# Complex linear attention and two expert layers: transposed queries and keys laid out by chunk, time and head

**Profiler page.** The page is one execution under the profiler, slowest core; times in us unless marked ns, Lnnn a source line. Parts: engine busy times, 40 slices in busy tenths (PEclk is TensorE's granted clock), DMA queues, the critical chain, the costliest instruction groups (busy, mean ns, idle before and its releaser), DMA issues. The chain is left out here.

```text
span 1115.8 us, 15383 instructions
## 1 busy us (share of the span) xinstructions
PE 864.5 (77%) x5628; PEld 761.8 (68%) x5628; DVE 632.6 (57%) x1203; ACT 473.6 (42%) x828; POOL 72.1 (6%) x95
## 2 busy tenths in 40 slices
PE   0123389993233899964699997699999999999998
PEld 0123379992133899932599997588888888888887
DVE  5999956679999455406667775343333333333332
ACT  5667555436765423223356554333323332232322
POOL 1000000000000000000224232000000000000000
PEclk9866589995665899987699999699999999999999
DMA  3222032122210011174685641200101000000000
GB/s 106 85 85 65 21 100 51 44 64 87 85 64 22 22 44 43 34 262 152 203 305 193 223 167 37 85 1 1 58 1 57 0 29 29 1 29 1 29 1 29
DMA packets 43307, 81.24 MB, mean 73 GB/s; under 512 B 6978, under 2 KB 26714, under 8 KB 42976
## 3 DMA queue, kind: packets, MB, share of 16 engines
q1 hardware_dynamic: 36192, 64.71, 17.2%
q0 software_dynamic: 3712, 10.81, 3.5%
q10 hardware_dynamic: 3328, 4.72, 1.5%
HBM read 68.19 MB, written 12.91 MB: 73 GB/s over the span
## 5 line engine op out<-in xcount | busy, mean ns | idle before, releaser
L550 PE MATMUL banks<-attention 128*96 128x128 f32 x384 | 80.4, 399 | 189.4 <-ACT attention L269 131.8
L1490 PE MATMUL banks<-dense_xT,w_even 128*128 128x512 f32 x864 | 215.9, 395 | 1.4 <-DVE dense_xT L1389 1.4
L1412 DVE TENSOR_TENSOR leaky<-low,banks 128x512 f32<-128x512 f32 x96 | 66.0, 688 | 257.4 <-ACT low L1452 257.4
L1503 PE MATMUL banks<-dense_hT,w_out_split 128*128 128x512 f32 x864 | 211.6, 389 | 0.0
L550 PEld LDWEIGHTS banks<-attention 128*96 128x96 f32 x384 | 70.1, 190 | 199.3 <-ACT attention L269 140.6
L1490 PEld LDWEIGHTS banks<-dense_xT,w_even 128*128 128x128 f32 x864 | 163.0, 190 | 35.6 <-DVE dense_xT L1389 1.8
L1503 PEld LDWEIGHTS banks<-dense_hT,w_out_split 128*128 128x128 f32 x864 | 162.0, 188 | 34.6 <-DVE dense_hT L1415 0.8
L1452 ACT ACTIVATE low<-banks 128x512 f32<-128x512 f32 x96 | 57.4, 598 | 272.6 <-PE banks L1490 272.6
L601 PE MATMUL banks<-attention 96*96 96x96 f32 x512 | 85.9, 249 | 0.2
L603 PE MATMUL banks<-attention 96*96 96x96 f32 x512 | 85.2, 248 | 0.0
L436 DVE TENSOR_TENSOR attention<-attention 128x192 f32<-128x192 f32 x190 | 67.7, 356 | 4.9
(11 more groups left out here) (179 smaller groups left out, 1321.1 us busy)
## 6 DMA issues: line engine op xcount, KB each, us to landing
w_raw_even<-in_moe_w SPq DMA_DIRECT2D x8, 1536.0 KB, 7.0
w_raw_odd<-in_moe_w SPq DMA_DIRECT2D x8, 1536.0 KB, 9.6
attention<-in_a_re SPq DMA_DIRECT2D x16, 288.0 KB, 3.0
attention<-in_a_im SPq DMA_DIRECT2D x16, 288.0 KB, 3.3
attention<-in_v POOLq DMA_DIRECT2D x16, 288.0 KB, 4.9
attention<-in_k SPq DMA_DIRECT2D x16, 288.0 KB, 3.7
attention<-in_q SPq DMA_DIRECT2D x16, 288.0 KB, 4.2
x_rows<-attention ACTq DMA_DIRECT2D x16, 288.0 KB, 2.7
```

The costliest lines, as they stand in the source:

```text
L550: ins = nc.tensor.transpose(psT[n % 4][:D2, i * P:(i + 1) * P], tile[:, (j % NB) * TPB + i].rearrange("p c d -> p (c d)"), ident)
L1412: nc.vector.tensor_tensor(act_h[:, g % 3], low[:, g % 3], psH[g % 3], ALU.max).then_inc(s_act, 1)
L1490: ins = nc.tensor.matmul(psH[g % 3], W_in[:, a, k, f * P:(f + 1) * P], xT[:, n % 2, b, k], start=(k == 0 and (a, b) == SPLIT[0]), stop=(k ...
L1503: ins = nc.tensor.matmul(psO[m], W_out[:, a, f, m * P:(m + 1) * P], hT[:, g % HR, b], start=(f == 0 and (a, b) == SPLIT[0]), stop=(f == KF ...
```

**Starting point.**

- median of 3 runs: 1118.57 us (1115.63 to 1119.63)
- the profiled execution, its own time: 1117.43 us
- its span in the profile: 1115.8 us
- PE busy (matmul): 864.5 us, 77%
- PEld busy (weight load, overlaps PE): 761.8 us, 68%
- DVE (VectorE) busy: 632.6 us, 57%
- ACT (ScalarE) busy: 473.6 us, 42%

**Reference program.**

```python
# attention: B=4, H=8, S=768, D=48; a is scaled to a magnitude below 1
for t in range(S):
    S_re, S_im = ar * S_re - ai * S_im, ar * S_im + ai * S_re      # ar, ai: (B, H, D, 1) at step t
    S_re += einsum('bhd,bhe->bhde', k[:, :, t], v[:, :, t])
    y[:, :, t] = einsum('bhd,bhde->bhe', q[:, :, t], S_re)
x = y as 3072 rows of 384
x = x + gate * relu(x @ w1[e]) @ w2[e]     # for rows with x @ w_skip > 0, e the best of 8 experts
out = leaky(x @ w_in) @ w_out              # 384 -> 2048 -> 384, leaky(h) = max(0.01 h, h)
```

**Modification.**

`QT` and `KT` keep their size and their logical index (head, chunk, time), but in memory the order becomes chunk, time, head: the 16 heads of one time step lie next to each other. A head's 96 columns of a chunk, contiguous before, are then 96 words with a step of 16 words (64 bytes). ScalarE's copy writes in the order chunk, time, head, and reads PSUM in the same order; the count and size of all instructions stay.

```diff
-    QT = mem("q_transposed", NH * S)[:D2].rearrange("p (h c l) -> p h c l", h=NH, c=NC)
-    KT = mem("k_transposed", NH * S)[:D2].rearrange("p (h c l) -> p h c l", h=NH, c=NC)
-    QTn, KTn = (t.rearrange("p h c l -> p (h c) l") for t in (QT, KT))
+
+    QT = mem("q_transposed", NH * S)[:D2].rearrange("p (c l h) -> p h c l", h=NH, c=NC)
+    KT = mem("k_transposed", NH * S)[:D2].rearrange("p (c l h) -> p h c l", h=NH, c=NC)
...
-                    out = (QTn if j < NB else KTn)[:, :, l0:l0 + TPB]
-                    src = psT[n % 4][:D2].rearrange("p (l n) -> p n l", l=TPB)
+                    out = (QT if j < NB else KT)[:, :, :, l0:l0 + TPB].rearrange("p h c l -> p c l h")
+                    src = psT[n % 4][:D2].rearrange("p (l h c) -> p c l h", l=TPB, c=NC)
                     nc.scalar.copy(out, src).then_inc(s_ev, 1)
```

**Effect.** Change in run time: +7.7%.

| | before | after |
|---|---|---|
| median, us | 1119.1 (1115.63 to 1119.91, 4 runs) | 1205.6 (1199.91 to 1207.2, 4 runs) |
| span of the profiled execution, us | 1115.8 | 1204.9 |
| first chunk loop, start of the first record of line 569 to start of the last of line 603, us | 100.6 | 146.0 |
| second chunk loop, the same, us | 100.6 | 141.5 |
| between the loops, us | 120.8 | 121.0 |

The kernel became slower: the ratio is 1.0773, 95% interval 1.0755 to 1.0790. The two chunk loops grew by 45.4 and 40.9 us, 86.3 of the 89.1 us by which the span grew; what makes the queries and keys, and all that follows the loops, kept its time within 2 us. Of the runs told here one, the highest with only the keys changed (1174.89 us), was in a slower state and is left out of its ratio.

What follows compares the result with a forecast made beforehand. The prediction took TensorE to bound the chunk loops: doubling the fetch of 1248 records adds 105 us, idle moments hide perhaps 10, so about +95 gives 1213 us. It predicted 1210 us, range 1115 to 1250.

Steps and rivals of the forecast that it cites:

- The loops are bound by TensorE, so what its records cost is paid in full.: Chunk loops: TensorE bounds, 40.00 of 40 us busy, at 84 and 83 ns a record, so its fetch is on the path.
- ScalarE's copies, with runs of 16 words in place of 4, change nothing.: Making queries and keys: copies at 585 ns each stand beside a busier VectorE, so any gain or loss is off the path.
- A stepped fetch comes at about half the pace, for either operand.: TensorE's fetch in the loops: separate words 64 bytes apart come at about half of one element per 0.87 ns, an estimate.
- All 1248 records pay 84 ns, 105 us in all.: Chunk loops: 512 scores, 224 transposes and 512 queries against the state all step 64 bytes; doubling adds 105 us.
- About 10 us of idle time hide a part.: Ends of the chunk loops: idle moments hide perhaps 10 of the 105 us, leaving about +95.
- The sum, 1213 us, and the forecast of 1210: Whole kernel: about +95 us gives 1213 us; predicted 1210, with 0.60 for slower.
- The strongest way to the other side: an fp32 element is fetched slowly enough for a step to cost nothing.: TensorE's fetch: at one element per 0.87 ns a step is free, time stays about 1118 us; 0.33 for the same.

**Why the prediction was right.**

The main cause of the loss is the fetch of TensorE. With the step of 16 words a record of 96 columns in a matmul that reads queries or keys takes some 160 to 171 ns in place of 84, in loops where TensorE hardly waits for anything; the two loops grew by 45.4 and 40.9 us, and the kernel went from 1119.1 to 1205.6 us.

- *The loops are bound by TensorE, so what its records cost is paid in full.* Right but for about 2 us a loop that waits had already cost, told below. It was busy in 40.00 of 40 us before and after; the records in such a stretch fell from 459 to 339.
- *ScalarE's copies, with runs of 16 words in place of 4, change nothing.* Right in the outcome. A copy took 585 ns before and 586 after, and the stretch between the loops 120.8 and 121.0 us. The runs are longer than the prediction says: the 16 heads of four time steps lie end to end, 64 words.
- *A stepped fetch comes at about half the pace, for either operand.* This was an estimate without a row, and for the matmuls it held; that it was so near is luck as far as the prediction goes, which gave 0.33 to no change and a range from no change at all to a loss half as large again. With only the queries stepped, the scores, whose moving columns are the queries, went to 162 ns; with only the keys stepped, the scores, whose weights are the keys, went to 165 ns. With both it was 171 ns, so the price of two stepped operands is hardly more than that of one, as if the two were fetched side by side. Queries alone cost 81.6 us, keys alone 35.3 us; the sum of 117 is more than the 86.5 of both together, since the scores pay once.
- *All 1248 records pay 84 ns, 105 us in all.* This is the term that was mis-sized. The 224 transposes read the keys with the same step and pay about 3 ns each, 0.7 us in place of 18.8. The 1024 others pay 76 to 87 ns each, which makes 256 x (87 + 76) ns = 42 us a loop; the second loop grew by 40.9. Why the transposes are spared isn't shown. With only the keys stepped their weight load grew from 127 to 162 ns, no longer than the 165 at which a matmul without a step keeps its 84 ns, so a load that was shorter to begin with may have had room; no run tests this.
- *About 10 us of idle time hide a part.* It was about 2 us a loop, 4 in all. The profile before shows TensorE busy for 99.85 of the 100.6 us of a loop, but the last 32 score records of a loop, held up by VectorE's masks, took 4.07 us before and 5.24 after, so that they paid 1.2 us of their 2.6.
- *The sum, 1213 us, and the forecast of 1210* came near the measured 1205.6 partly because errors went against each other: 18 us too much for the transposes, against about 6 us less hidden than thought and 4.5 us that no term held. These 4.5 us are what the first loop of the profiled run grew more than the second: TensorE's granted clock stood at 0.50 from 155 until past 170 us there, and at 1.00 in the kernel before. With only the queries stepped the same came in the second loop, at 0.50 from 415 to 425 us, which took 142.4 us where the first took 139.8; with only the keys stepped both loops ran at 1.00. That the change brings this delay about isn't shown.
- *The strongest way to the other side: an fp32 element is fetched slowly enough for a step to cost nothing.* It is nearly true of a step of 8 bytes only: with two chunks interleaved, so that a head's elements lie 2 words apart, the kernel took 1122.65 us and a score record 89 ns. With 4 words, 16 bytes, it took 1214.59 us and 182 ns.

**What to carry to other kernels.**

Where TensorE sets the pace with short fp32 matmuls, let the elements of a fetch, weights or moving columns, lie next to each other: two in every 16 bytes nearly keep the pace, one in 16 or 64 bytes halves it. This is shown for records of 96 columns in fp32 at the full clock. A layout that is neutral for the engine that writes it (ScalarE's copy here) has to be priced at the engine that reads it. Price each kind of record by itself: the transposes here pay next to nothing for the same step.

**What the runs showed of the hardware.**

- The price has a cliff between a step of 8 and one of 16 bytes: 84 ns a record when contiguous, 89 at 8 bytes, 182 at 16 and 171 at 64, the two in the middle from one execution each. Sixteen bytes are a little dearer than 64.
- A stepped score record takes the same time at both clocks, 171 ns at 1.00 and 166 at 0.50, while records without a price of the step slow down, the transposes from 85 to 88 ns to 152. So what holds up the stepped fetch doesn't go with TensorE's granted clock.
- A transpose's weight load of 96 x 96 in fp32 is shorter than a matmul's, 127 against 165 ns in the records. With only the keys stepped, at the full clock, it came to 162 ns, and its pace stayed at 83 ns.
- TensorE was busy without a gap from 155 to 170 us after the change and yet granted 0.50 (1.2 GHz of 2.4). The first loop, which holds this stretch, took 4.5 us more than the second, and its first chunk 22.95 us against 18.26.
